# Weight splitting of a two-layer mixture of experts: low half moved from VectorE to GpSimd, with a scaling pass of its own

**Profiler page.** The page is one execution under the profiler, slowest core; times in us unless marked ns, Lnnn a source line. Parts: engine busy times, 40 slices in busy tenths (PEclk is TensorE's granted clock), DMA queues, the critical chain, the costliest instruction groups (busy, mean ns, idle before and its releaser), DMA issues. The chain is left out here.

```text
span 2016.2 us, 62408 instructions
## 1 busy us (share of the span) xinstructions
PE 1881.2 (93%) x16614; PEld 1641.2 (81%) x16615; DVE 1477.3 (73%) x4042; ACT 1239.1 (61%) x3079; POOL 738.5 (37%) x1100
## 2 busy tenths in 40 slices
PE   4799999999999995999999999999499999999998
PEld 3678878878787884888888888888499999989997
DVE  6578999968888874677877777776466666666666
ACT  1266666657777773677777766666355555555555
POOL 0003333333333334154444454545433333333333
PEclk9699999989999996999999999999699999999999
DMA  9402433312333312133333311111111111111110
GB/s 224 127 21 81 122 112 109 102 40 66 100 120 105 118 41 71 28 92 101 97 107 107 98 45 46 45 44 30 47 50 51 47 47 47 43 47 49 49 47 27
DMA packets 131599, 148.78 MB, mean 74 GB/s; under 512 B 33070, under 2 KB 102842, under 8 KB 131520
## 3 DMA queue, kind: packets, MB, share of 16 engines
q1 hardware_dynamic: 90944, 87.57, 16.0%
q0 software_dynamic: 19328, 38.19, 5.7%
q10 hardware_dynamic: 21248, 22.04, 3.5%
HBM read 90.41 MB, written 42.39 MB: 66 GB/s over the span
## 5 line engine op out<-in xcount | busy, mean ns | idle before, releaser
L1862 DVE SCALAR_TENSOR_TENSOR hT_l<-ps_hidden,hT_l 128x512 f16<-128x512 f32 x412 | 283.1, 689 | 184.9 <-ACT hT_l L1819 161.5
L1568 DVE SCALAR_TENSOR_TENSOR hT_l<-ps_hidden,hT_l 128x512 f16<-128x512 f32 x412 | 282.6, 686 | 135.8 <-ACT hT_l L1514 124.6
L1819 ACT ACTIVATE hT_l<-ps_hidden 128x512 f16<-128x512 f32 x412 | 240.0, 597 | 229.8 <-PE ps_hidden L1761 228.5
L1514 ACT ACTIVATE hT_l<-ps_hidden 128x512 f16<-128x512 f32 x412 | 245.4, 596 | 179.0 <-PE ps_hidden L1447 123.1
L1901 POOL DMA_INDIRECT out<-out_rows_l,out_slots_l x206 | 200.5, 973 | 381.0 <-DVE out_rows_l L1870 342.2
L1761 PE MATMUL ps_hidden<-xT_l,W 128*128 128x256 f16 x2472 | 339.0, 274 | 1.0 <-DVE xT_l L1848 1.0
L1447 PE MATMUL ps_hidden<-xT_l,W 128*128 128x256 f16 x2472 | 338.4, 273 | 1.1 <-DVE xT_l L1563 1.1
L624 POOL DMA_INDIRECT rows<-att_rows,att_slots x192 | 188.1, 980 | 395.1 <-ACT exps L969 344.1
L1461 PE MATMUL ps_y<-W,hT_l 128*128 x1648 | 307.1, 279 | 8.7 <-DVE hT_l L1568 8.6
L1775 PE MATMUL ps_y<-W,hT_l 128*128 x1648 | 293.8, 273 | 1.2 <-DVE hT_l L1862 1.2
L907 PE MATMUL ps_out<-expsT,V 128*128 128x512 f32 x864 | 274.4, 426 | 0.3 <-ACT oT L979 0.3
(11 more groups left out here) (190 smaller groups left out, 3113.0 us busy)
## 6 DMA issues: line engine op xcount, KB each, us to landing
x_l<-rows SPq DMA_DIRECT2D x206, 130.0 KB, 2.1
w_chunk<-in_moe_w SPq DMA_DIRECT2D x48, 512.0 KB
kv_raw<-in_kv SPq DMA_DIRECT2D x16, 768.0 KB, 10.0
q<-in_q SPq DMA_DIRECT2D x48, 256.0 KB
W<-weight_parts SPq DMA_DIRECT2D x16, 512.0 KB, 3.5
w_chunk<-in_moe_w ACTq DMA_DIRECT2D x16, 512.0 KB
W<-weight_parts ACTq DMA_DIRECT2D x16, 512.0 KB, 3.0
w_raw<-in_moe_w ACTq DMA_DIRECT2D x8, 512.0 KB, 10.3
```

Of the source, the lines that this page charges most:

```text
L1514: nc.scalar.activation(hT[:, p, 0, :], psH[:, (HP * h + p) % HB, :], ACT.Relu).then_inc(h_high, 1)
L1568: nc.vector.scalar_tensor_tensor(out=hT[:, p, 1, :], in0=psH[:, (HP * h + p) % HB, :], scalar=0.0, in1=hT[:, p, 0, :], op0=ALU.max, op1=AL ...
L1819: nc.scalar.activation(hT[:, p, 0, :], psH[:, p, :], ACT.Relu).then_inc(h_high, 1)
L1862: nc.vector.scalar_tensor_tensor(out=hT[:, p, 1, :], in0=psH[:, p, :], scalar=0.0, in1=hT[:, p, 0, :], op0=ALU.max, op1=ALU.subtract).then ...
```

**Timings so far.**

| | before |
|---|---|
| median of 3 runs | 2021.49 us (2017.97 to 2023.94) |
| profiled execution, its own time | 2017.97 us |
| its span | 2016.2 us |
| TensorE busy | 1881.2 us (93%) |
| VectorE busy | 1477.3 us (73%) |
| ScalarE busy | 1239.1 us (61%) |
| GpSimd busy | 738.5 us (37%) |
| TensorE busy in the 40 us from 1220 us on, with no split | 39.52 us |
| mean granted TensorE clock | 0.969 of full speed |

**Computes.**

```python
def _moe2_ref(x, expert_emb, tau, w1, w2):
    xn = x / (np.linalg.norm(x, axis=-1, keepdims=True) + 1e-06)
    en = expert_emb / (np.linalg.norm(expert_emb, axis=-1, keepdims=True) + 1e-06)
    logits = xn @ en.T / tau
    expert_idx = np.argmax(logits, axis=1)
    ...
    for e in range(E):
        mask = expert_idx == e
        h = np.maximum(x[mask] @ w1[e], 0.0)
        out[mask] = gate_w[mask, None] * (h @ w2[e])
    return out

def reference(**kwargs):
    ...
    x = attn_out.reshape(B * S, D)
    x = _moe_ref(x=x, **moe_kwargs)      # as above, but logits = x @ w_gate
    return _moe2_ref(x=x, **moe2_kwargs)
```

**Change tried.** GpSimd scales the loaded chunk in place (`pool_scale`, tile 0, between the router's mask and its root). ScalarE then makes the high part from the scaled chunk without a scale of its own, at the end of tile 0 instead of behind the first block of tile 1. GpSimd subtracts to make the low part (`pool_low`, start of tile 1); VectorE's four pieces are gone. The placing DMA is issued one step earlier, at `p` = 0 of tile 2.

```diff
@@ WeightSplit
+        self.scaled = sem("chunk_scaled")
...
+    def pool_scale(self, pool, e, w):
+        pool.wait_ge(self.loaded, e * 32 + (16 * w + 16))
+        scale = self.k.wscale[:, self.layer, w:w + 1].to_broadcast([P, FF])
+        self.nc.gpsimd.tensor_tensor(self.raw, self.raw, scale, ALU.mult).then_inc(self.scaled, 1)
+
+    def act_high_scaled(self, act, e, w):
+        act.wait_ge(self.scaled, e * 2 + (w + 1))
+        self.nc.scalar.activation(self.parts[:, :, 0, :], self.raw.rearrange("p (b c) -> p b c", c=P),
+                                  ACT.Copy).then_inc(self.high, 1)
+
+    def pool_low(self, pool, e, w):
+        pool.wait_ge(self.high, e * 2 + (w + 1))
+        self.nc.gpsimd.tensor_tensor(self.parts[:, :, 1, :], self.raw.rearrange("p (b c) -> p b c", c=P),
+                                     self.parts[:, :, 0, :], ALU.subtract).then_inc(self.low, 1)
...
-    PIECES = 4
-
-    def vec_low_piece(self, dve, e, w, piece):
...
@@ first_experts, scalar
                         if at == 0 and p == 0:
                             split.load(act, e, cur)
-                        if at == 1 and p == 0:
-                            split.act_high(act, e, cur)
-                        if at == 2 and p == 1:
+                        if at == 0 and p == 3:
+                            split.act_high_scaled(act, e, cur)
+                        if at == 2 and p == 0:
                             split.place(act, e, cur)
@@ first_experts, vector
-                if at == 2 and e is not None:
-                    split.vec_low_piece(dve, e, cur, 3)
...
-                if at == 1 and e is not None:
-                    split.vec_low_piece(dve, e, cur, 0)
...
-                if at == 1 and e is not None:
-                    split.vec_low_piece(dve, e, cur, 1)
...
-                if at == 1 and e is not None:
-                    split.vec_low_piece(dve, e, cur, 2)
@@ first_experts, gpsimd
                 if at == 0 and routes(g - 1):
                     router.pool_mask(pool, g - 1, 1 - cur)
+                    if e is not None:
+                        split.pool_scale(pool, e, cur)
                     router.pool_root(pool, g - 1, 1 - cur)
...
                 if at == 1:
+                    if e is not None:
+                        split.pool_low(pool, e, cur)
                     if routes(g - 2):
                         router.pool_fill(pool, "factor", g - 2, cur)
```

**Estimate beforehand.** The prediction took TensorE to bound the split stage, with a new wait on GpSimd's scaling: 2021.5 us before, plus 11 of stall, minus 2 given back, gives 2030.5, predicted as 2031 us, range 2020 to 2050.

**Effect.** The edit cost 1.4% of the run time.

| | before | after |
|---|---|---|
| median of 6 runs | 2017.87 us (2015.62 to 2023.94) | 2047.87 us (2044.5 to 2051.87) |
| profiled span | 2016.2 us | 2047.3 us |
| TensorE busy | 1881.2 us | 1889.5 us |
| VectorE busy | 1477.3 us | 1490.3 us |
| ScalarE busy | 1239.1 us | 1238.4 us |

The changed kernel takes 1.0144 times as long, 95% interval 1.0125 to 1.0165: slower by about 30 us. (The median of 2021.49 us ahead of the prediction was of three of these six runs of the kernel before.) One number is odd at once: VectorE lost 64 pieces worth 30.5 us, and yet is busy for 13 us more.

What follows compares the result with a forecast made beforehand.

Steps and rivals of the forecast that it cites:

- TensorE bounds the stage: First expert layer during the splits: TensorE busy 39.23 of 40 us; freeing other engines gives back some 2 us over 285.
- VectorE's four pieces were off the path: Split stage: VectorE loses four pieces, about 1.9 us in each of 16 groups, without being on the path.
- GpSimd takes 2.2 us for the scaling: GpSimd's scaling of the 128x1024 chunk: open term, taken as 2.2 us, nearer to the slope.
- bounds of 1.5 and 5.8: GpSimd's scaling of 1024 elements: 1.5 us by the slope of two small tiles, 5.8 by whole time per element.
- the router's mask on GpSimd sets the start of the scaling: GpSimd, tile 0: the scaling runs behind the mask, which ended at 999.00, and ends at 1001.2.
- the handoff load, scaling, high part, ReLU, low part: Before TensorE's product: low part ends at 1003.65, product started at 1002.95; 0.7 us stall in each of 16 groups, 11 us.
- GpSimd's subtraction only has to be ready when ScalarE asks for it: GpSimd's subtraction, behind two sends, should end near the time ScalarE asks for it; nothing added.
- The opposite case named in the prediction: GpSimd scales in 1.5 us, the low part lands just in time, nothing stalls: 2019 us; no separate chance given.

**Why the prediction had the direction and missed the size.**

The main cause of the slowdown is a hold of VectorE by GpSimd. While GpSimd's new subtraction (2.13 us) runs, a six-element operation of VectorE that normally takes 0.12 us, the router's power, doesn't finish; it took 2.67 us in each of 16 groups. VectorE works in order, so the low part of the next hidden block came late, and TensorE, which sets the pace, stood for 1.66 to 1.70 us in each of these groups. The group period grew from 17.77 to 19.61 us, 16 x 1.84 = 29 us of the 30 measured. With that operation and one other small one moved a step out of the way, and all of the new GpSimd work kept, the kernel took 0.999 of the time before (0.9974 to 1.0006). With seven eighths of the subtraction left out and clears in their place, GpSimd operations that only write, of the same total length and with the order of VectorE unchanged, it took 1.0002 (0.9983 to 1.0021).

The forecast was 2031 us (2020 to 2050), slower by a stall of 11 us. That the kernel did get slower, and that 2047.87 us lies inside the range, is luck: the stall that the forecast added up costs nothing that can be measured, and the one that made the loss isn't in it. Point by point:

- That TensorE bounds the stage and that relief of the other engines gives back at most about 2 us: right. It was busy 39.23 of 40 us; the version free of the stall had a period of 17.73 us against 17.77, and 2015.46 us against 2017.56 of the kernel before beside it, a difference that isn't clear of noise.
- That VectorE's four pieces were off the path, and its freed time worth nothing by itself: no run took the pieces out alone. With the new handoff in place, the kernel that kept them took 1.0029 of the time before, and those without them and without the long stall 0.999 and 1.0002. And in the changed kernel the time wasn't freed. VectorE's busy time rose by 13 us, since 30.5 us of pieces went and 40.8 us of held power came (16 x (2.673 - 0.124)), with smaller differences elsewhere. An operation that is held counts as busy, so the hold looks like work and not like a wait.
- That GpSimd takes 2.2 us for the scaling, out of bounds of 1.5 and 5.8: near. It took 1.894 us, and the subtraction 2.136. (The bound of 5.8 us is the whole time of the tile of 48 elements for each of its elements, times 1024, and not of the small one, as it was put; the tile of 6 elements would give 37 us.) The Trainium skill, "GPSIMD Engine Reference", section 3.1, has about 2.6 cycles an element; with the 1.2 GHz of its section 1 that is an estimate of 2.2 us for 1024 elements, which agrees with the subtraction's 2.136 us and is above the scaling's 1.894.
- That the router's mask on GpSimd sets the start of the scaling: in the changed kernel it was the landing of the chunk, which GpSimd waited for 14 times, 13.2 us in all; in the version with the two operations moved, only 0.3 us.
- That the handoff load, scaling, high part, ReLU, low part costs 0.7 us of stall in each group, 11 us: this term was mis-sized. With the hold removed and the handoff kept it was 0.18 us in one group of the trace, TensorE's waits for VectorE in the stage sum to 2.8 us against 5.8 before, so that the new stalls are no longer than those that went, and the total cost is nothing that can be measured. In that group the scaling ended 1.85 us behind the mask and not 2.2, and from its end to the end of the low part it took 2.30 us (the high part 1.06 in place of 1.14) and not 2.45; with both, the same sum gives 0.2 us. In a group of the changed kernel, where the scaling also waited 1.12 us for the chunk, it was 0.41 us. With the scaling and the early high part alone, and VectorE's pieces kept, the kernel was 0.29% slower (0.13 to 0.45%).
- That GpSimd's subtraction only has to be ready when ScalarE asks for it: this is the step that failed. The sum asked when the subtraction ends and who waits for its result, and added nothing. It didn't ask what it does to an engine that has no dependency on it, and so left out the term that made the loss: 1.84 us in each group, 29 us.
- The opposite case named in the prediction, that nothing stalls and 2 us come back for 2019 us, didn't need the scaling in 1.5 us. With 1.894 us, and the hold out of the way, the stall left is 0.18 us in a group, less in sum than what went, and the kernel took 2015.46 us against 2017.56.

The Trainium skill, "SBUF — State Buffer", section "Who interferes with whom", states that VectorE with two SBUF inputs contends with GpSimd operations that read SBUF and not with those that only write, that operations such as tensor_scalar can contend by a mode with two ports, when their operands allow it, and that VectorE with one SBUF input, outside such modes, doesn't contend. The runs agree: power with two inputs took 2.67 us, power as a tensor_scalar 2.67 us (that kernel took 1.0165 of the time before), and another operation of the router with two SBUF inputs, slot_int, ran in 0.15 us inside a clear. A reciprocal, one SBUF input, ran in its 0.18 us inside the scaling.

What stays open is how the hold begins. What is shown is its end: the held operation ended 0.03 or 0.04 us behind the subtraction, in the five traces that have one. But power started 0.49 to 0.52 us before the recorded start of the subtraction and ought, at 0.12 us, to have been through by then. In a version with the subtraction on GpSimd but no scaling pass, the one power that was held (2.77 us) started 0.61 us before it, and those that started 1 us or more before it took 0.12 us. With clears in place of seven eighths of the subtraction, at the same distance as in the changed kernel, power took 0.30 to 0.32 us and was through before the recorded start of the block that was left. What GpSimd runs at that point is the indirect DMA that sends rows, and this one holds VectorE too, for a short time. In the kernel before:

```profile
943.16 0.97 POOL L1238 DMA_INDIRECT rows<-grp_rows,grp_slots  x1 [1.57 <-issue]
...
943.74 0.39 DVE L1311 TENSOR_SCALAR grp_sum_eps<-grp_sum 128x6 f32<-128x6 f32 x1
```

This tensor_scalar took 0.17 us in the median; here it ended with the indirect DMA, at 944.13. So a hold doesn't need a long operation of elementwise work. But the tensor_tensors with two SBUF inputs that started at such a point in the kernel before weren't held, and power was one of that kind in the changed kernel, so the indirect DMA alone doesn't explain it. Records of GpSimd are rough, and the subtraction may begin to read before its recorded start; no run tells.

**What to carry to other kernels.**

Before moving elementwise work from VectorE to GpSimd, list the VectorE operations that will run beside it, above all tiny ones that come just ahead of an operation on the path: a six-element operation can be held for the whole of the GpSimd operation (2.67 us in place of 0.12 here), and everything behind it in VectorE's list with it. Afterwards, look for untouched small lines whose mean has jumped; they stand under busy, not under idle. The cheap cure is order: here moving two such operations by one step kept the new division of work and removed a loss of 30 us, while halving the GpSimd instruction removed none of it.

**What the runs showed of the hardware.**

- A tensor_tensor of 128x1024 on GpSimd took 1.894 us with a broadcast operand (fp32) and 2.136 us for fp32 less fp16 to fp16; a clear of 128x896 took 0.86 us in fp32 and in fp16.
- The hold ignored instruction boundaries: with the subtraction cut into two of 1.17 and 1.16 us, one held operation of VectorE took 2.80 us.
- VectorE's operations that read PSUM and one SBUF tensor weren't held: the low part of 128x512 took 0.65 us beside the scaling, as at that place in the kernel before, and 0.69 us beside the subtraction, its usual time.
- GpSimd's indirect DMA held VectorE for short: in the kernel before, all 42 tensor_scalars and casts that started 0.30 to 0.43 us ahead of its recorded end ended within 0.01 us of that end, 0.06 to 0.26 us late. The 12 tensor_tensors with two SBUF inputs that started there took their usual time.
